# Second expert layer of a routed mixture: the two parts of the hidden activations in one product of 448 columns, halves added by VectorE

## The edit

From item 1 on, `ht_hi` and `ht_lo` of one slice lie side by side in one array `ht` of 2 x 224 columns. The product of w_hi with the high and with the low part becomes one product of 448 columns: its first half of the bank gets w_hi by h_hi, its second half w_hi by h_lo. The third product (w_lo by h_hi, 224 columns) goes on top of the first half. So a slice d now stands in `psVD` as two halves that have still to be added, and VectorE does this with one TENSOR_REDUCE of 448 numbers to 224 that writes `Y`, where ScalarE's copy stood. Item 0 keeps its three products, and ScalarE takes it out as before.

```diff
-        ht_hi = sb("ht_hi", [P, FT1, CAP], F32R)
-        ht_lo = sb("ht_lo", [P, FT1, CAP], F32R)
+        ht = sb("ht", [P, FT1, 2, CAP], F32R)
+        ht_hi, ht_lo = ht[:, :, 0, :], ht[:, :, 1, :]
...
-                    o = psVD[:, d % 2, 0:CAP]
+                    o = psVD[:, d % 2, 0:2 * CAP]
...
-                        pe.matmul(o, w_hi[slot][:, w], h_hi, start=(f == 0), stop=False)
-                        pe.matmul(o, w_hi[slot][:, w], h_lo, start=False, stop=False)
-                        mm = pe.matmul(o, w_lo[slot][:, w], h_hi, start=False, stop=(f == FT1 - 1))
+                        if first:
+                            pe.matmul(o[:, 0:CAP], w_hi[slot][:, w], h_hi, start=(f == 0), stop=False)
+                            pe.matmul(o[:, 0:CAP], w_hi[slot][:, w], h_lo, start=False, stop=False)
+                        else:
+                            pe.matmul(o, w_hi[slot][:, w], ht[:, f, :, :], start=(f == 0), stop=False)
+                        mm = pe.matmul(o[:, 0:CAP], w_lo[slot][:, w], h_hi, start=False, stop=(f == FT1 - 1))
```

On VectorE (the same four calls are added behind the hidden slices of item 8):

```diff
+            def out_columns(it, at, d):
+                dve.wait_ge(s_y, KD * it + d + 1)
+                o = psVD[:, d % 2, :]
+                nc.vector.tensor_reduce(Y[:, d, bass.ds(at, CAP)], o[:, 0:2 * CAP].rearrange("p (i n) -> p n i", i=2),
+                                        AX.X, ALU.add).then_inc(s_ye, 1)
...
                     if not (first and par == 0):
                         xe_lo_part(it + 1)
+                    if not (first and par == 0):
+                        at = item_place(dve, it)
                     for c in range(4):
                         dve.wait_ge(s_whi, 8 * it + 12 + c + 1)
                         lo_quarter(nc.vector, 3 - 2 * par, c, s_wlo)
+                        if c < 2 and not (first and par == 0):
+                            out_columns(it, at, c)
                     if first and par == 0:
                         xe_lo_part(it + 1)
+                    else:
+                        out_columns(it, at, KD - 2)
+                        out_columns(it, at, KD - 1)
```

More of the change, by code:

```diff
@@ L1478, in hidden_hi, with first_columns @@
                 nc.scalar.activation(hidden_at(first, f)[0], psS[:, f % 4, 0:CAP], ACT.Relu).then_inc(s_hhi, 1)
-            def out_columns(it, at, d):
-                act.wait_ge(s_y, KD * it + d + 1)
-                nc.scalar.activation(Y[:, d, bass.ds(at, CAP)], psVD[:, d % 2, 0:CAP], ACT.Copy).then_inc(s_ye, 1)
+            def first_columns(d):
+                act.wait_ge(s_y, d + 1)
+                nc.scalar.activation(Y[:, d, 0:CAP], psVD[:, d % 2, 0:CAP], ACT.Copy).then_inc(s_ye, 1)
             xe_hi_part(0, gathered=True)
@@ L1503, in body @@
                     it = 2 * i + par
[L1504 to L1509, removed]
                     for f in range(0 if not (first and par == 0) else FT1, FT1):
@@ L1524, in body @@
                         act.wait_ge(s_pos, 1)
-                    out_columns(it, at, 0)
+                        first_columns(0)
                     hi_quarter(3 - 2 * par, 2, s_whi)
-                    out_columns(it, at, 1)
+                    if first and par == 0:
+                        first_columns(1)
                     hi_quarter(3 - 2 * par, 3, s_whi)
@@ L1530, in body @@
                         xe_hi_part(it + 1)
-                    out_columns(it, at, 2)
-                    out_columns(it, at, 3)
+                        first_columns(2)
+                        first_columns(3)
             over_items(act, body)
             def later(m):
-                at = item_place(act, m)
                 act.wait_ge(s_xp, m + 1)
@@ L1546, in later @@
                     hidden_hi(m, f)
-                for d in range(KD):
-                    out_columns(m, at, d)
                 act.wait_ge(s_ye, KD * m + KD)
@@ L1553, in _ @@
             with act.If(n > NE):
-                at = item_place(act, NE)
                 for f in range(FT1):
@@ L1560, in _ @@
                         hi_quarter(2, f - 4, s_vhi)
-                for d in range(KD):
-                    out_columns(NE, at, d)
                 act.wait_ge(s_ye, KD * NE + KD)
@@ L1758, in later @@
                     hidden_lo(m, f)
+                at = item_place(dve, m)
+                for d in range(KD):
+                    out_columns(m, at, d)
             n = item_count(dve)
@@ L1766, in _ @@
                         lo_quarter(nc.vector, 2, f - 4, s_vlo)
+                at = item_place(dve, NE)
+                for d in range(KD):
+                    out_columns(NE, at, d)
                 later_items(dve, n, later)
```

## The program it belongs to

```python
logits = x @ w_gate                      # x: 1536 tokens of 512
expert_idx = np.argmax(logits, axis=1)   # 8 experts
for e in range(E):
    xe = x[expert_idx == e]
    h = np.maximum(xe @ w1[e], 0.0)      # 512 -> 1024
    ye = h @ w2[e]                       # 1024 -> 512
    out[mask] = gate_w[mask, None] * ye
```

## Baseline

| what | us |
| --- | --- |
| median of 3 runs | 807.01 (806.98 to 808.05) |
| the profiled execution, its own time | 810.97 |
| its span in the trace | 808.6 |
| attention, start to 306 | 306.0 |
| routing and item 0, 306 to 354.6 | 48.6 |
| items 1 to 8, 354.6 to 531.8 | 177.2 |
| dense pair, 531.8 to the end | 276.8 |

### Its profile

One profiled execution on the slowest core, in us unless ns is written; L12 is line 12 of the kernel. 1 busy time (PEld: TensorE's weight loads), 2 busy tenths in 40 slices (PEclk: granted clock), 3 DMA queues, 4 the chain that ended last, 5 costly groups with the idle time before them and its releaser, 6 DMA issues.

```text
span 808.6 us, 13269 instructions
## 1 busy us (share of the span) xinstructions
PE 782.1 (97%) x5263; PEld 717.4 (89%) x5263; DVE 388.6 (48%) x640; ACT 301.5 (37%) x454; POOL 164.5 (20%) x163
## 2 busy tenths in 40 slices
PE   7889999999999998999999999999999999999996
PEld 7779999999999998999999999978888888888885
DVE  5725455354554556776666665456250504232230
ACT  4234443444434622546555665445021201211011
POOL 2302212122130003370000000013041403232131
PEclk9999999999999999899999999999999999999999
DMA  6745647566485607478665665331001000000001
GB/s 135 160 98 138 149 102 171 116 151 151 92 239 124 189 1 272 145 200 218 199 202 207 231 231 195 119 144 66 1 1 53 0 1 1 26 27 1 0 14 39
DMA packets 76028, 93.13 MB, mean 115 GB/s; under 512 B 45968, under 2 KB 45968, under 8 KB 75984
## 3 DMA queue, kind: packets, MB, share of 16 engines
q1 hardware_dynamic: 73680, 86.20, 38.5%
q0 software_dynamic: 2304, 6.31, 2.4%
HBM read 59.31 MB, written 12.73 MB: 89 GB/s over the span
## 4 chain that ended last, share of the span: by engine, by line
PE 59%; DVE 2%; ACT 0%; issue 0%; POOL 0%; ACTq 0%; DVEq 0%
PE psS L1431 5%; PE psS L1429 5%; PE psS L1430 5%; PE psS L1348 4%; PE psS L1346 4%; PE psS L1347 4%; PE psVD L1363 4%; PE psVD L1365 4%; PE psVD L1364 4%; PE psVD L1447 3%; PE psM L1447 3%; PE psVD L1446 3%; PE psM L1446 3%; PE psVD L1448 3%; PE psM L1448 3%; DVE w_lo L503 1%
## 5 line engine op out<-in xcount | busy, mean ns | idle before, releaser
L684 PE MATMUL psVD<-Vp,PT 128*128 128x128 f32 x1152 | 150.2, 278 | 1.2 <-DVE neg_max L1049 1.2
L684 PEld LDWEIGHTS psVD<-Vp,PT 128*128 128x128 f32 x1152 | 145.9, 194 | 2.0 <-issue 1.5
L1841 POOL TENSOR_TENSOR g_lo<-gf,g_hi 128x512 fp32r<-128x512 f32 x48 | 62.1, 1293 | 313.7 <-ACT g_hi L1587 313.5
L1049 DVE TENSOR_REDUCE neg_max<-psM 128x1 f32<-128x768 f32 x90 | 86.1, 957 | 63.0 <-PE psM L658 62.6
L503 DVE TENSOR_TENSOR w_lo<-w_raw,w_hi 128x1024 fp32r<-128x1024 f32 x88 | 104.8, 1224 | 21.6 <-ACT w_hi L499 21.0
L1797 DVE TENSOR_SCALAR tmin<-psS,alpha_c 128x512 f32<-128x512 f32 x48 | 36.0, 751 | 149.4 <-PE psS L1431 149.1
L875 ACT ACTIVATE PT<-psS 128x768 f32<-128x768 f32 x96 | 76.9, 812 | 70.6 <-PE psS L676 70.6
L1587 ACT ACTIVATE g_hi<-gf 128x512 fp32r<-128x512 f32 x48 | 30.4, 634 | 163.1 <-DVE gf L1800 163.1
L499 ACT ACTIVATE w_hi<-w_raw 128x1024 fp32r<-128x1024 f32 x88 | 90.5, 1056 | 1.3 <-DMA w_raw<-in_moe_w 1.3
L1346 PE MATMUL psS<-xe_hi,w_hi 128*128 128x224 f32 x284 | 77.9, 274 | 1.4 <-DVE xe_lo L1711 1.4
L1348 PE MATMUL psS<-xe_hi,w_lo 128*128 128x224 f32 x284 | 78.0, 275 | 0.0
(11 more groups left out here) (267 smaller groups left out, 1451.2 us busy)
## 6 DMA issues: line engine op xcount, KB each, us to landing
w_raw<-in_moe_w SPq DMA_DIRECT2D x18, 2048.0 KB, 10.4
xs_slots<-zero SPq DMA_DIRECT2D x8, 784.0 KB
K<-Kh SPq DMA_DIRECT2D x32, 192.0 KB, 3.0
w_raw<-in_moe_w_in SPq DMA_DIRECT2D x2, 2048.0 KB, 9.1
w_raw<-in_moe_w_out SPq DMA_DIRECT2D x2, 2048.0 KB, 11.1
xe_n<-xs_slots SPq DMA_DIRECT2D x16, 224.0 KB, 8.9
Qn<-in_q SPq DMA_DIRECT2D x16, 192.0 KB, 5.1
Kn<-in_k SPq DMA_DIRECT2D x16, 192.0 KB, 4.0
```

What stands on the lines that cost most here:

```text
L684: mm = pe.matmul(psV[:, PVS * t:PVS * t + P], PT[par][:, c, t * P:(t + 1) * P], Vp[par][:, c, :], start=(c == 0), stop=(c == T - 1))
```

## A guess before measuring

TensorE, busy 177.17 of 177.20 us in items 1 to 8, was taken as the bound. Terms -4.66 + 0.39 + 0.26 = -4.0 us took the median from 807.01 to 803.0 us; range 801.5 to 806.4.

## On the chip

Run time went down by 0.68%.

The changed kernel takes **802.82 us** (median of 10 runs, 800.44 to 804.90) where the kernel before, timed beside it, takes 808.12 (10 runs, 806.98 to 810.70): ratio 0.9932, 95% interval 0.9916 to 0.9948, or 5.5 us less (4.2 to 6.8). The forecast was 803.0 and 4.0 less. Faster, and inside the range; whether for the reasons given is what the rest is about.

A forecast was written before the change was run, and what follows sets the result against it.

The forecast's parts named there:

- 256 pairs by 18.2 ns, 4.66 us: Layer 2, items 1 to 8: each merged pair of products saves TensorE the once-per-product part, 0.0182 us, 4.66 us in all.
- The reduction takes 0.62: VectorE, each slice: one reduction of 448 numbers in PSUM takes 0.62 us; bounds 0.36 and 1.24.
- VectorE is 0.2 us early in items 2 to 7: Layer 2: slice 0's reduction frees its bank 0.2 us before TensorE wants it for slice 2, so no stall.
- The read of the place is hidden: VectorE's sequencer reads the item's place, 0.9 us, while running 1.3 us ahead of the engine: no cost.
- Item 1, +0.4: Item 1's weights land late, so its reduction makes TensorE wait in layer 2: +0.4 us, once.
- The seam, +0.26: Behind item 8 TensorE waits for the last slice; a 0.62 us reduction replaces the 0.36 us copy: +0.26 us.
- VectorE late in every item: Rival: TensorE's wait for the bank takes the place of the gain; 803.8 to 806.4 us, chance 0.20.
- Two narrow prices for a wide one: Rival: a 448-column product costs two of 224, so TensorE saves nothing; 807.7 us, chance 0.06.
- the whole fixed part gone: Rival: the wide product loses its once-per-product part too, saving 36.4 ns a pair, 9.3 us; 798.4 us, chance 0.04.
- VectorE as the bound: Rival: slow reading of pairs 224 apart, 1.87 us, lets VectorE set layer 2's pace; 811.8 us, chance 0.04.
- a price for changing width: Rival: switching product width costs 0.09 us in each of 256 pairs, 23 us; 826 us, chance 0.02.
- The clock behind item 8: Rival: TensorE's gap there grows to 2.0 us and the clock halves for 6.5 us, losing 3.2; 806.2 us, chance 0.06.

The follow-up runs named there:

- e1: Against the kernel before: only the 448-column product; ScalarE's copy of the first half stays, nobody adds the second. 802.35 us, ratio 0.9930.
- e3: Against the changed kernel: each VectorE reduction done twice, the first into an array nobody reads. 809.39 us, ratio 1.0017 to the kernel before.
- e4: The changed kernel repeated unchanged. 804.00 us, ratio 0.9954 to the kernel before.
- e10: The changed kernel with three idle TensorE stretches filled by unread products, as e5, on the chip of e9. 801.99 us, ratio 0.9921 to the kernel before.
- e11: The changed kernel unchanged, a third time, on another chip. 803.21 us, ratio 0.9934 to the kernel before.
- e5: Against the changed kernel: unread products fill TensorE's gaps in the routing, ahead of item 1 and behind item 8. 799.95 us, ratio 0.9894 to before.
- e8: Against the changed kernel: last slice of item 8 in three products with ScalarE's copy, as before. 802.9 us, ratio 0.9930 to the kernel before.
- e2: Against the changed kernel: three products of 224 again, into two halves that VectorE's reductions add. 809.64 us, ratio 1.0014 to the kernel before.
- e6: The kernel before repeated unchanged for its trace, one timed execution. 809.74 us.
- e7: The kernel before unchanged, a third time for its trace, one timed execution. 806.81 us.
- e9: The kernel before with the gap fillers of e5. 806.27 us, ratio 0.9970 to the kernel before.

## Looking back

### Why the prediction was right, step by step

- **TensorE sets the pace, and a product out of its list is time off the span.** Right. e1, with nothing but this, has the whole gain.
- **256 pairs by 18.2 ns, 4.66 us: right in kind, 0.3 to 0.4 us too small.** Counted inside a layer 2, where no border of a stage disturbs the starts: in before from the second product (388.52) to the first of the next stage are 95 distances, in after from the second wide product (384.87, above) to the last wide one 30 pairs. Before, then after:

```profile
399.13 0.28 PE L1346 MATMUL psS<-xe_hi,w_hi 128*128 128x224 f32 x1
```

```profile
394.34 0.37 PE L1367 MATMUL psVD<-ht,w_hi 128*128 128x448 f32 x1
```

10.61 / 95 = 0.1117 for a narrow product, 0.3351 for three of them; 9.47 / 30 = 0.3157 for a pair. That saves 19.4 ns, 5.0 us over 256; the distances from stage to stage give 0.64 / 32 = 20 ns and 5.1. The prediction had 0.3345 and 0.3163. So the mis-sized term is each of the two prices, by 0.6 ns: the 10.70 us of the earlier trace rows was a stretch I had cut, where 96 x 0.1117 is 10.72, and a wide product takes 0.3157 - 0.1117 = 0.204, between my two lines (0.2048 and 0.203, the second thrown away). A difference of 18 ns between terms of 330 does not forgive more. The Trainium skill, page "TensorE: Matmul & The Clock Gate", has columns/2.4 + 2.5 ns in its section "Back-to-back issue gap" and columns/1.2 for a weight load in its section "LDWEIGHTS (loading the stationary operand)"; an estimate from that page puts the pair at 189 + 107 = 296 ns. The trace does not agree: 316.
- **The reduction takes 0.62.** Right to the row: 620 ns. Pairs 224 apart cost no more than neighbours.
- **VectorE is 0.2 us early in items 2 to 7.** Right. The reduction ends at 389.28, and slice 2 wants the bank 16 pairs behind the layer's start, at 389.6, less the 0.13 of a hand-over: 0.2. TensorE's list of waits has no row for `Y`. e3 measured the margin from the other side, 0.17.
- **The read of the place is hidden.** Right. VectorE's sequencer did it from 386.3 on, before the engine was through with `xe_lo`, which runs from 386.46 to 387.61 (columns: shortest, median and longest ns, first and last start):

```profile
L1214 DVEq TENSOR_LOAD <-items_i x1: 326/326/326, 386.3 to 386.3; - x1
L1214 DVEq SEQ_ASSERT  x1: 23/23/23, 386.9 to 386.9; - x1
```

- **Item 1, +0.4.** Did not come in after, e4, e10 and e11, and came as 0.91 in e5. It hangs on when a transfer lands, which the profile of before showed once. In the traces where it can be read it lands between 11.2 and 14.9 us behind item 1's first product, and ScalarE wants it at 13.0 where layer 1 ran at the full clock (14.6 where it did not), so most executions have no stall. I had put one execution's late transfer down as the rule.
- **The seam, +0.26.** It is +0.58. The 0.26 of the longer instruction is there; 0.3 are between two branches of ScalarE's sequencer ahead of `y_hi` (e8), a term that the prediction did not have. Why they are longer stays open.
- **Rivals.** VectorE late in every item: no, by 0.17 us (its own terms, 1.0 and 3.8, put it at 804.0 to 806.8, not at the 803.8 to 806.4 stated). Two narrow prices for a wide one, the whole fixed part gone, VectorE as the bound, a price for changing width: no, by the 10.16. The clock behind item 8: **partly yes**. With gaps of 2.05 to 3.0 us it fell in e2, e3, e8 and e11, and stayed in after, e4 (2.33) and e6 (2.02); with 1.75 it did not fall (before, e7, e1). But ahead of item 1 it fell behind a gap of 1.8 (e1, e6, e7) and stayed behind one of 2.0 (e4), so the length of the gap, by which I had judged, does not decide it. I gave it 0.06 and 3.2 us; it came in one of three executions of the changed kernel, at 1.5 us. The price was taken from a fall to 0.50 that lasted over 6.5 us; the ones behind item 8 go to 0.50 as well, but last about half as long.
- **What I did not see at all.** Item 0, which the diff leaves with its three products, takes 0.3 us more in the unfilled kernels with VectorE's reductions (after, e2, e3, e4, e8, e11, 24.73 to 24.79) than in those without (e1, e6, e7, e9, 24.45 to 24.46). In its middle ScalarE waits for the last scatter of tokens (`xs_slots`, issued by GpSimd) to land. Without reductions (e7, item 0 begins at 324.42), then with them (e4, 322.78):

```profile
332.45 0.36 ACT L1478 ACTIVATE ht_hi<-psS 128x224 fp32r<-128x224 f32 x1 [1.75 <-DMA xs_slots<-X,slot_u]
```

```profile
331.08 0.36 ACT L1481 ACTIVATE ht<-psS 128x224 fp32r<-128x224 f32 x1 [2.02 <-DMA xs_slots<-X,slot_u]
```

That is 8.03 and 8.30 us into item 0. All that ScalarE and VectorE do from there to `xe_lo`, for which TensorE waits ahead of item 1, is later by it. GpSimd issued the scatter at the same distance in both. What differs is one read of instructions by the DMA, which e4 has between 330.3 and 330.9 (7.5 to 8.1 us into item 0) and e7 not in the same stretch of its item 0:

```profile
q14 instruction: 1, 0.01, 3.8%
```

All eight traces of kernels with reductions have this read at 7.7 and the landing at 8.05 (e5) to 8.34 (e11); e1, e6, e7 and e9 have it at 8.4 and the landing at 8.01. (In the first profile of before item 0 began later, and the scatter had landed long before it was wanted.) That the read, moved by the longer code, holds up the scatter's last part is read from these times; no run moved the code alone.

The account: -5.1 + 0.6 + 0.3 = -4.2, plus up to 1.5 in executions whose clock falls behind item 8. The timings say -5.5 (4.2 to 6.8), -3.8 (2.3 to 5.2) and -5.3 (3.6 to 7.1), and -4.3 with the gaps filled. The mechanism was right, but that the forecast of -4.0 came so near is in part luck, because its errors nearly cancel: the pair's saving was 0.4 too small and item 1's stall 0.4 too much, both against the change, and the seam and item 0 were 0.6 too little, for it.

### What to carry to other kernels

Where TensorE is the bound at full clock, price a merged product by distances between starts, counted inside one loop over as many products as it has; what is saved is a small difference of two such prices. Work given to another engine is free only by its margin, and one experiment that doubles it reads that margin off the chip. Take two or three profiles of a kernel before explaining a difference of a few microseconds by a few instructions: here chance alone, above all through the granted clock, moved single stages by 1.6 to 4.7 us.

### What the runs showed of the hardware

- A wide product (448 columns, fp32r) with its own weights, followed by a narrow one (224) on others, takes 0.316 us for the pair, where three narrow ones took 0.335. The narrow one starts 0.21 behind the wide one, the next wide one 0.10 behind the narrow one: the part that comes once per product does not lie evenly, only the sum follows the forecast.
- A reduction of 448 numbers in PSUM to 224, adding pairs 224 apart, takes 620 ns, on the line of reductions of 384 neighbours to 24 (556) and 768 to 1 (957).
- The granted clock behind a gap of TensorE of 2 to 3 us falls in some executions of the same kernel and not in others (e11 and e4, both 2.33). It goes to 0.50; one such fall cost 1.5 us in the dense pair and 1.6 in layer 1 of item 1. The first 314 us of the same code took 313.7 to 318.1 us, longer the lower the mean clock between 15 and 65 us was. With fillers in the gaps the clock stayed at 1.00 in the filled stretches of e5, e9 and e10; this gave 2.3 us in the kernel before, and in the changed one 1.2 us on the same chip, which is within the noise.
